# Reordering ScalarE's and VectorE's queues in layer 1's first tile, and a later start for attention chunks 9 to 23

**Trace summary.** One profiled execution on the slowest core, in us unless ns is written; L12 is line 12 of the kernel. 1 busy time (PEld: TensorE's weight loads), 2 busy tenths in 40 slices (PEclk: granted clock), 3 DMA queues, 4 the chain that ended last, 5 costly groups with the idle time before them and its releaser, 6 DMA issues.

```text
span 887.5 us, 15988 instructions
## 1 busy us (share of the span) xinstructions
PE 871.4 (98%) x6496; PEld 712.6 (80%) x6496; DVE 608.2 (69%) x992; ACT 414.0 (47%) x737; POOL 0.8 (0%) x10
## 2 busy tenths in 40 slices
PE   8799999999999999999999999999999999999997
PEld 7678778888888888888888888888888888888886
DVE  8899887677777777855577856556565655556563
ACT  4645544344345344433455644444544544544543
POOL 0000000000000000000000000000000000000000
PEclk7999999999999999999999999999999999999999
DMA  8655233124233212301353401001001001000001
GB/s 232 190 156 161 86 118 121 42 76 145 58 104 113 77 55 64 117 1 36 130 176 105 160 1 72 37 0 72 36 1 72 36 1 72 36 0 1 36 1 38
DMA packets 32430, 67.31 MB, mean 76 GB/s; under 512 B 3296, under 2 KB 19040, under 8 KB 30816
## 3 DMA queue, kind: packets, MB, share of 16 engines
q1 hardware_dynamic: 32080, 66.18, 23.0%
q10 hardware_dynamic: 272, 0.05, 0.0%
HBM read 47.74 MB, written 18.48 MB: 75 GB/s over the span
## 4 chain that ended last, share of the span: by engine, by line
PE 89%; DVE 7%; issue 2%; ACT 2%; DMA 0%; SPq 0%; ACTq 0%; DVEq 0%
PE ps L540 41%; PE ps L503 41%; PE ps L346 2%; PE ps L435 1%; PE ps L387 1%; PE ps L420 1%; DVE w_hl L495 1%; DVE h_sb L554 1%; DVE dec_sb L295 1%; DVE g_hl L570 1%; DVE kx_sb L304 1%; DVE am_sb L360 1%; DVE dec_sb L308 1%; DVE g_sb L559 0%; DMA raw_sb<-raw 0%
## 5 line engine op out<-in xcount | busy, mean ns | idle before, releaser
L503 PE MATMUL ps<-x_hl,w_hl 128*128 128x512 f32 x1728 | 424.1, 390 | 6.4 <-ACT a_sb L550 4.9
L540 PE MATMUL ps<-g_hl,w_hl 128*128 128x512 f32 x1728 | 428.2, 392 | 0.0
L503 PEld LDWEIGHTS ps<-x_hl,w_hl 128*128 128x128 f32 x1728 | 323.7, 188 | 76.7 <-issue 4.2
L540 PEld LDWEIGHTS ps<-g_hl,w_hl 128*128 128x128 f32 x1728 | 321.2, 188 | 70.1
L566 ACT ACTIVATE g_hl<-g_sb 128x512 fp32r<-128x512 f32 x192 | 120.6, 628 | 145.7 <-DVE g_sb L559 141.4
L570 DVE TENSOR_TENSOR g_hl<-g_sb,g_hl 128x512 fp32r<-128x512 f32 x192 | 132.0, 687 | 63.6 <-ACT g_hl L566 63.6
L583 DVE TENSOR_SCALAR a_sb<-h_sb 128x512 f32<-128x512 f32 x96 | 41.0, 427 | 140.0 <-ACT h_sb L577 140.0
L577 ACT ACTIVATE h_sb<-ps,bias 128x512 f32<-128x512 f32 x96 | 66.1, 688 | 120.5 <-PE ps L503 120.5
L591 ACT ACTIVATE h_sb<-a_sb 128x512 f32<-128x512 f32 x96 | 60.7, 633 | 66.3 <-DVE a_sb L586 66.3
L550 ACT ACTIVATE a_sb<-ps,bias 128x512 f32<-128x512 f32 x96 | 65.7, 684 | 41.2 <-PE ps L503 40.7
L554 DVE SCALAR_TENSOR_TENSOR h_sb<-a_sb 128x512 f32<-128x512 f32 x96 | 65.9, 687 | 20.4 <-ACT a_sb L550 20.3
(11 more groups left out here) (70 smaller groups left out, 302.9 us busy)
## 6 DMA issues: line engine op xcount, KB each, us to landing
w_raw<-w SPq DMA_DIRECT2D x32, 384.0 KB, 3.3
raw_sb<-raw SPq DMA_DIRECT2D x22, 448.0 KB, 4.7
x_dram<-o_hl SPq DMA_DIRECT2D x6, 1536.0 KB, 5.2
x_hl<-x_dram SPq DMA_DIRECT2D x6, 1536.0 KB, 6.8
raw_sb<-raw SPq DMA_DIRECT2D x22, 228.4 KB, 3.4
v_sb<-v_in SPq DMA_DIRECT2D x24, 192.0 KB, 3.1
out<-o_hl SPq DMA_DIRECT2D x18, 256.0 KB, 2.1
x_dram<-y_sb SPq DMA_DIRECT2D x44, 96.0 KB, 2.1
```

Of the source, the lines that this page charges most:

```text
L503: mm = pe.matmul(ps[:, bank, :], w_hl[:, j, a, k * P:(k + 1) * P], x_hl[:, slot, c, k, :], start=k == 0 and i == 0, stop=k == KT - 1 and i ...
L540: mm = pe.matmul(ps[:, O_BANK + k, :], w_hl[:, j, a, DM + k * P:DM + (k + 1) * P], g_hl[:, m % 3, c, :], start=j == 0 and i == 0, stop=j = ...
```

**Timings so far.**

| | before |
|---|---|
| median of 3 runs | 889.64 us |
| profiled execution, its own time | 889.36 us |
| its span | 887.5 us |
| PE (TensorE) busy | 871.4 us, 98% |
| DVE (VectorE) busy | 608.2 us, 69% |
| ACT (ScalarE) busy | 414.0 us, 47% |
| busy in 40 to 70 us: PE, DVE, ACT | 27.08, 28.19, 15.09 us |
| busy in 70 to 100 us: PE, DVE, ACT | 28.71, 26.95, 15.65 us |
| busy in 100 to 130 us: PE, DVE, ACT | 29.27, 25.53, 14.66 us |
| busy in 130 to 160 us: PE, DVE, ACT | 30.00, 23.10, 13.30 us |

**Reference program.**

```python
for t in range(S):
    state = alpha[:, :, t, :, None] * state + np.einsum('bhd,bhe->bhde', k[:, :, t], v[:, :, t])
    y[:, :, t] = np.einsum('bhd,bhde->bhe', q[:, :, t], state)
x = np.ascontiguousarray(attn_out.transpose(0, 2, 1, 3)).reshape(B * S, H * D)
# layer 1
h = x @ w_in
g = np.where(h >= 1, h, np.where(h <= -1, 0.0, (h + 1) ** 2 / 4))
x = g @ w_out
# layer 2
h = x @ w_in2
g = h * np.cos(h)
out = g @ w_out2
```

**Patch.** The chunks' steps: chunk 9 and all behind it begin one step later (chunk 9 at step 14 for 13, chunk 10 at 18 for 17, chunk 23 at 70 for 69), and chunk 8's last slot (SLOT_C) moves from step 13 to 14. In the first tile (m < 16) ScalarE's queue puts the guards of `later` and the high half of g ahead of `urgent`, which is the keys' copy and y's copy; from m = 16 on the order is as before. Ahead of the first step VectorE does its last pick before the second weight tile, the state's decay two places later, and chunk 5's keys (`dve_prep_x`) no longer there but in step 0, behind the low half of g. Which instructions there are doesn't change.

```diff
-STARTS = {g: 3 * (g - FIRST) - 2 if g <= EASY + 1 else 3 * FIRST + 1 + 4 * (g - EASY - 1) for g in range(FIRST, CHUNKS)}
+STARTS = {g: 3 * (g - FIRST) - 2 if g <= EASY else 3 * FIRST - 2 + 4 * (g - EASY) for g in range(FIRST, CHUNKS)}
 SLOT_A = {s: g for g, s in STARTS.items() if g > FIRST}
 SLOT_B = {s + 2: g for g, s in STARTS.items()}
-SLOT_C = {s + (3 if g <= EASY else 4): g for g, s in STARTS.items()}
+SLOT_C = {s + (3 if g < EASY else 4): g for g, s in STARTS.items()}
 STEP_MASK = {s + 2: g for g, s in STARTS.items()}
-PREP_X = {s - (2 if g <= EASY + 1 else 3): g for g, s in STARTS.items() if g > FIRST + 1}
+PREP_X = {max(s - (2 if g <= EASY + 1 else 3), 0): g for g, s in STARTS.items() if g > FIRST}
 PREP_P = {s - (1 if g <= EASY + 1 else 2): g for g, s in STARTS.items() if g > FIRST}
 SPLIT_X = {s + 4: g // 2 for s, g in SLOT_C.items() if g % 2 == 1}
...
+                if later is not None and m < FT:
+                    later(act, m)
+                if m < FT:
+                    act_g_hi(act, s, m)
                 if urgent is not None:
                     urgent(act, m)
-                act_g_hi(act, s, m)
+                if m >= FT:
+                    act_g_hi(act, s, m)
                 if m in SPLIT_X:
                     act_x_hi(act, s, SPLIT_X[m])
-                if later is not None:
+                if later is not None and m >= FT:
                     later(act, m)
...
-            if m in PREP_X:
+            if m in PREP_X and PREP_X[m] > FIRST + 1:
                 act_guard(act, PREP_X[m], 0)
...
             dve_prep_p(dve, FIRST)
-            dve_state_decay(dve, FIRST, 0)
             dve_x_lo(dve, sem, 0)
             dve_pick_lo(dve, 2)
+            dve_pick_lo(dve, 3)
             w_lo(dve, sem, 1)
-            dve_pick_lo(dve, 3)
+            dve_state_decay(dve, FIRST, 0)
             w_lo(dve, sem, 2)
-            dve_prep_x(dve, FIRST + 1)
             dve_mlp(dve, sem, dve_urgent, dve_later, dve_judge, dve_flag)
```

**After the run.** Change in run time: -0.47%.

The changed kernel takes 885.36 us (median of 6 runs, 884.28 to 887.38) against 889.65 us before (6 runs, 889.3 to 891.35): a ratio of 0.9953, 95% interval 0.9937 to 0.9968, so 4.3 us faster. The profiled execution took 884.68 us, and its span is 882.9 us for 887.5.

The account below looks back on a forecast made before the run. TensorE was taken to bound the kernel nearly everywhere. Gains of 1.9 us up to step 3 and 2.0 us from three later waits sum to 3.9 us, giving 885.8 us, between 884.4 and 888.2.

Parts of the forecast that it names:

- The bound: TensorE bounds the kernel nearly everywhere; only its waits in layer 1's first tile, 6.2 us, can be given back.
- the first term of the sum: From the start up to step 3 of the first tile: 1.9 us gained by the new order.
- the second term: Three later TensorE waits for ScalarE's ramp, behind step 3 in the first tile: nearly all of 2.0 us removed.
- two of the reasons given: First tile: the last pick's move ends the 1.28 us wait; later chunk 9 mask and chunk 10 keys help remove 2.0 us.
- The feared waits at the tile boundaries: Tiles 2 to 5: x's split ends one step nearer the first hidden tile; TensorE might wait 1.5 us at each.
- The strongest case for a slower kernel: Tiles 2 to 5: 1.5 us waits at each, evacuations meeting the states, about 891.5 us; chance of slower 0.05.

**Why the prediction was right, and where it wasn't.**

The prediction was 885.8 us, 3.9 us faster, with a range of 884.4 to 888.2 us. The kernel took 885.36 us beside 889.65 us before, and 886.23 us in a second set beside 890.36 us before. From the first hidden tile on it gained 3.35 us. The bound and the first term of the sum held. That the time came so close is in part luck: the second term gave 2.5 us for the 2.0 us forecast, a cost of 1.1 us was missed, and two of the reasons given were not the ones that the runs show.

**The main cause is ScalarE's order in the first tile.** With this order alone, put into the kernel before, the stretch from the first hidden tile to the first store of the last output tile went from 847.62 to 843.76 us and the time to 886.26 us, against 890.36 us before beside it. With the order alone undone in the changed kernel the time was 889.09 us against 889.49 us before beside it, and the stretch 847.02 us for 844.27 us. In the steps that copy y, the high half of g and a guard (ScalarE's test of a chunk's decays, which TensorE doesn't wait for) stood between y's copy and the next ramp, 1.2 us of ScalarE's queue in step 3 (57.89 to 59.11 us), and TensorE's next hidden tile waits for that ramp. With the guards alone put back behind, the hidden tile of step 5 waited 0.77 us for its ramp and the stretch grew by 1.39 us; that leaves 1.36 us of the 2.75 us for the high half, which was not tried by itself. Taken one after another, the order gave 3.86 us, VectorE's start beside it 0.63 us more, and the later steps took 1.14 us back. The shares depend on what else is there: undone last, the order was worth 2.75 us.

**The bound was right.** The prediction said that TensorE bounds the kernel outside the first tile, and that only its waits in that tile, 6.2 us, could be given back. They went from 6.4 us (with 0.2 us for x at the very start) to 2.9 us, and the stretch fell by 3.35 us. From 130 to 430 us TensorE is busy throughout in both traces (300.00 us of 300). The feared waits at the tile boundaries, where x's split now ends one step nearer to its first hidden tile, didn't come: up to 884 us the profile names no wait for x behind the first tile. The 1.5 us of room that the prediction counted there was not measured.

**The gain up to step 3 was 2.0 us for the predicted 1.9.** Measured from the first hidden tile to the keys' and values' product of step 3, it took 27.55 us before, 27.09 us with the new start alone of these two parts, 26.19 us with ScalarE's order alone, and 25.55 us with both. The prediction gave only the sum; its 0.8 us by which VectorE comes out ahead would leave 1.1 us for ScalarE's order. The hidden tile of step 2 did come 3.0 us earlier, as forecast, and 2.5 us of that is the start's, since with the order alone it came 0.5 us earlier. But chunk 5's keys still have to be done in step 0, and 1.22 us is lost at once at the hidden tile of step 3, for a ramp behind a late high half of g. What stays of the start at this point is 0.5 to 0.6 us, and 1.4 to 1.5 us is the order's. The prediction had seen that TensorE would give part back, so the sum held. It named the last pick, moved ahead of a weight tile, as what ends the first wait of 1.28 us. By the rows the larger share is another's: the state's decay, which waited 1.49 us for TensorE ahead of the low half of x, now stands behind it, so that this half came 1.71 us earlier against the first hidden tile, and the pick adds about 0.7 us. No run separates the two.

**The second term came, and half a microsecond more; one of its reasons didn't hold.** The later waits of this kind were to give 2.0 us. The later waits before were 1.29, 0.38 and 0.35 us. Up to chunk 8's product of keys and values, which the first two precede, the gain rose from 2.0 to 3.9 us (74.88 us behind the first hidden tile before, 70.97 us after), and the third, whose end is worth 0.6 us, went too: 2.5 us in all. The prediction credited the later chunks with a part of it. With ScalarE's new order they gave nothing: with the later steps undone the waits for the ramp were 2.1 us for 2.7 and the stretch 1.14 us shorter, and with ScalarE's order alone, on the old steps, no such wait was left behind step 2's. With ScalarE's old order under the new start and the later steps, the second and third of the three waits were gone too, but not the first, and the whole gained 0.60 us; there the later chunks may have helped, which no run separates.

**What it missed is a wait at the hidden tile of step 16.** The prediction said of the later steps that they could only lose, but looked for the loss at the tiles behind. It lay at the end of the first tile, where 1.4 us of attention work moved from ahead of a hidden tile to behind it, and where the preparation of chunk 9's queries, 1.9 us of VectorE, moved ahead of the gate (VectorE's work on the ramp's result), so that the ramp for that tile came 1.4 us later. With the old steps there were 2.27 us of room, and the two together took 2.8 us. The wait cost about 1.1 us, 0.58 us of it as a named wait. Set against the 0.6 us that the end of the old wait of 0.35 us at the next hidden tile is worth (on the old steps chunk 8's and chunk 9's products of keys and values start 15.05 us apart for 15.68 us before), it brought the 3.9 us down to 3.35 us in the trace. The timed 4.3 us hide this, and here the forecast was lucky: medians of the same kernel differ by 0.9 us from one set of runs to another (885.36 and 886.23 us after, 889.49 and 890.36 us before).

The strongest case for a slower kernel, 1.5 us of waiting at each of four tiles, was given little weight, and none of it came.

**What to carry to other kernels.**

When an engine's queue holds work for two chains, list what stands between the last operation of the side chain and the next one that TensorE waits for: here moving 1.2 us of work that nobody awaited at that point from behind the side chain to ahead of it, into idle time of the same queue, gave 3.86 us by itself. Work taken off the front of a busy engine comes back a step later if that engine is the pacing one: 2.5 us at the first landmark were 0.5 to 0.6 us at the next. A slot that is moved away from ahead of a waiting instruction takes its cover along, and its preparation on another engine moves with it and can delay what the instruction waits for, so each move of filler work is a change to the waits at both its old and its new place. Where the starts of runs vary, compare traces from a landmark behind the varying part.

**What the runs showed of the hardware.**

The first hidden tile started between 33.26 and 35.17 us in the eight traces, over code that is the same in all up to 31 us. What the traces show to differ there is TensorE's clock. 32 matmuls for one chunk's scores took 1.00 us at the upper level (granted 1.00, 2.4 GHz) and 1.70 us at the lower one (0.50, 1.2 GHz), in the trace of the kernel before:

```profile
8.31 1.00 PE L346 MATMUL ps<-qi_sb,kx_sb 48*64 48x112 f32 x32
12.79 1.70 PE L346 MATMUL ps<-qi_sb,kx_sb 48*64 48x112 f32 x32
```

Windows of the changed kernel (stretch, its length, busy time and number of instructions of PE, PEld, DVE, ACT and POOL, granted clock, DMA share, GB/s):

```profile
8.00:10.00 2.00, 1.04 (x36) 0.89 (x37) 1.97 (x5) 0.64 (x2) 0.00 (x0) 1.00 1.10 317
10.00:12.00 2.00, 1.61 (x64) 1.27 (x64) 2.00 (x4) 1.36 (x4) 0.00 (x0) 0.74 1.03 262
12.00:14.00 2.00, 1.74 (x40) 1.74 (x44) 1.62 (x4) 0.50 (x2) 0.00 (x0) 0.50 1.03 262
...
18.00:20.00 2.00, 2.00 (x48) 1.70 (x48) 0.96 (x2) 0.00 (x0) 0.00 (x0) 0.50 0.07 25
20.00:22.00 2.00, 1.94 (x64) 1.72 (x58) 1.75 (x5) 0.69 (x2) 0.00 (x0) 0.70 0.69 161
```

In the changed kernel the granted clock falls to the lower level at about 11 us, after a stretch in which TensorE was busy 1.04 us of 2, and is back at about 21 us, after it was busy without a gap from 18 to 20 us. In the kernel before it fell at about 13 us and was back only at about 27 us, though TensorE was as busy from 18 to 20 us there (2.00 us of 2). In the trace with the later steps undone it fell only at 17 us and came back at about 27 us, and there the first hidden tile was the latest, 35.17 us. Over the eight traces the start of this tile goes with the time of the return: 33.26 to 33.67 us in the three where the clock was back at 21 us, 34.17 to 34.70 us in the three at 25.6 to 26.6 us. The one at 20.5 us started at 33.77 us, 0.5 us of it in a longer wait for x. No run sets the clock, so this is seen and not shown to be the cause.

Ahead of the first fall the clock column can't be taken as it stands. It reads 1.00 from 0 us on, but the 42 matmuls that the kernel issues first, all alike (128x128), pass at 7 in each us from 2 to 4 us in both traces; then the changed kernel goes on at 10 to 11 in each us, the kernel before at 6 to 7 until 6 us and at 11 to 12 behind it. The steps in pace look like the same two levels, though the profile names no lower clock there. These matmuls took 6.42 to 7.71 us over the eight traces, 6.42 and 6.89 us in the two of the changed kernel. The Trainium skill, "TensorE: Matmul & The Clock Gate", Part 1, calls the number of matmuls that run at the lower level run-variable for the same kernel; the 6.42 and 6.89 us agree. It advises not to fit to it, since it puts the penalty under 1% of a typical kernel's span. Here the start differs by 1.9 us of 885 between traces, 0.2%, and that is about half of the gain under study.

The end varies too: from the issue of the first store of the last tile to the end of the span it was 5.1 to 6.8 us over the eight traces.
